# Keys pooled by VectorE and GpSimd instead of VectorE alone, the last kv part halved, and two steps moved

## Chip, cores, metric

One core of a Trainium2 chip runs the kernel as one program. The metric is the device time of one execution in microseconds, the median of several. The profile is of one execution of the same program.

## The reference, cut to what matters

Three stages follow one another: attention of 12288 tokens over 768 pooled keys, then two feed-forward layers of width 2048. The change touches only how the keys come about and how the first queries are prepared.

```
kv_pool = kv.reshape(B, H // 4, 4, W // 4, 4, C).mean(axis=(2, 4))   # H 384, W 32, C 128
k = v = kv_pool.reshape(B, -1, C) @ w_sr                             # 768 keys
s = (q @ k.T) / sqrt(C);  a = softmax(s)                             # 12288 tokens
x = a @ v
x = relu(x @ w_in1) ** 2 @ w_out1
h = x @ w_in2;  g = P(h) / Q(h);  out = g @ w_out2
```

P is a cubic with the coefficients a, and Q is 1 + |b0| |h| + |b1| h^2.

## The kernel before, in words

All tensors lie transposed, with the 128 channels on the partitions. Numbers that go through fast matmuls are split into a high part (rounded to fp32r) and a low part (the rest), and a product is made of three matmuls: high by high, high by low, low by high. So q becomes qh and ql, the keys kh and kl, the values vh and vl.

**Loads.** SyncE's queue (L204 to L213) issues, in this order and without a wait between them: w_sr; 16 parts of kv into X, each of 6 of the 96 pooled rows (768 numbers in each of 128 partitions, 384 KB); the first two query chunks (256 KB each); and w_in1 (1 MB). Every part has its own semaphore. Later query chunks are issued inside a loop, each after GpSimd has made the low part of the chunk that it replaces.

**Pooling and keys.** VectorE waits for w_sr and scales it (L450). Then, for each kv part in order, it waits for the part's landing and sums blocks of 4 by 4 with one tensor_reduce (L470) into 48 columns of poolT. TensorE waits until the first 8 parts are pooled (the first half of the keys, a = 0), then makes the transposed keys (L606, into S[0]) and the values (L610, into OUTA), and behind them 6 matmuls whose result nobody reads (WARM, L617). Then it waits until all 16 parts are pooled and does the second half, a = 1. ScalarE rounds kh and vh from PSUM (L335, L337), and VectorE makes kl and vl from them (kv_lo, L457 and L460). kv_lo(0) stands in VectorE's order ahead of the 15th part; kv_lo(1) comes after the 16th part and after the first query chunk's high part (qh, L472). GpSimd makes the first ql (split_q, L245) after qh.

**First scores.** TensorE may start on the scores (L633) when kl is there for both halves (kl_rdy at 2), ident is there, and ql of chunk 0 is there. From here on the tiles of 128 tokens follow one another: scores, maximum (L495), exp (L357), reciprocal (L499), normalising by GpSimd (L260), transposing (L644), splitting of the transposed probabilities (L349, L511), and the product with the values (L658). The attention stage has 96 such tiles and the loop over them is written out by hand in steps of 8 tiles, with one order for each engine.

**The two layers.** After the attention stage the feed-forward layers run over 24 chunks of 512 tokens and 16 blocks of the width, 384 steps, again with a fixed order on each engine. Nothing in them is changed. TensorE's wait before them and the loads of their weights depend on the attention stage's progress.

**Who waits for whom around the change.** Every engine runs its instructions in the order of the code, so a wait holds up everything behind it on that engine. The part of VectorE's order that matters:

```
for b in range(KV_PARTS):
    if b == KV_PARTS - 2:
        kv_lo(0)
    dve.wait_ge(kv_in[b], 16)
    ...                                   # tensor_reduce of part b
dve.wait_ge(q_in[0], 16)
nc.vector.tensor_copy(qh[:, 0, :], qraw[:, 0, :]).then_inc(qh_rdy, 1)
...
kv_lo(1)
```

Of the kernel before, what the change touches and what calls it, by code (L numbers as in the profile page):

```python
# [20 lines left out]
F32 = mybir.dt.float32  # L21
F32R = mybir.dt.float32r
ALU = mybir.AluOpType
ACT = mybir.ActivationFunctionType
AX = mybir.AxisListType

P = 128
# [3 lines left out]
def build_program(nc, qT, kvT, w_sr, w_in1, w_out1, w_in2, w_out2, coef_a, coef_b, outT):  # L31
    C, N = qT.shape
    DFF = w_in1.shape[1]
    H, W, R = 384, 32, 4
    HP, WP = H // R, W // R
# [18 lines left out]
    H1_RING, H2_RING = 2, 4  # L54
    U_RING, W_RING, LN_RING, T_RING, R_RING, G_RING = 3, 4, 2, 6, 4, 4
    SCALE = 1.0 / float(C) ** 0.5
    KV_PARTS = 16
    WARM = 6
    Q_ONE = 1.0 + 1e-6
    assert C == P and N % (2 * T) == 0 and KEYS % P == 0 and HALF <= BANK and HALF % P == 0  # L60

    with ExitStack() as ctx:
# [6 lines left out]
        def sb(name, shape, dt, at=top):  # L69

            t = nc.alloc_sbuf_tensor_at(name, shape, dt, offset=at[0])
            n = 4
            for s in shape[1:]:
                n *= s
            at[0] += (n + 31) // 32 * 32
            assert at[0] <= base + ARENA, (name, at[0] - base)
            return t


        X = sb("X", [P, NCH * T], F32)  # L80
# [8 lines left out]
        atA, atB = [top[0]], [top[0]]  # L89
# [4 lines left out]
        qraw = sb("qraw", [P, 2, T], F32, atA)  # L94
        qh, ql = sb("qh", [P, 2, T], F32R, atA), sb("ql", [P, 2, T], F32R, atA)
        prob = sb("prob", [P, 2, 2, HALF], F32, atA)
        pnorm = sb("pnorm", [P, 2, KEYS], F32, atA)
        poolT = sb("poolT", [P, KEYS], F32, atA)
        wsr, wsr16 = sb("wsr", [P, C], F32, atA), sb("wsr16", [P, C], F32, atA)
        ident = sb("ident", [P, P], F32, atA)  # L100
        stat = sb("stat", [P, 5, 8], F32, atA)
        ub = sb("ub", [P, U_RING, T], F32, atB)
# [19 lines left out]
        def sem(name):  # L122
            return ctx.enter_context(nc.semaphore(name))


        kv_in = [sem(f"kv_in{i}") for i in range(KV_PARTS)]
        wsr_in, coef_in, wraw_in, wraw_free, wout_in = map(
            sem, ("wsr_in", "coef_in", "wraw_in", "wraw_free", "wout_in"))
        q_in = [sem("q_in0"), sem("q_in1")]
# [3 lines left out]
        pooled, wsr_rdy, k_mm, v_mm, kh_rdy, vh_rdy, kl_rdy, vl_rdy = map(  # L133
            sem, ("pooled", "wsr_rdy", "k_mm", "v_mm", "kh_rdy", "vh_rdy", "kl_rdy", "vl_rdy"))
# [11 lines left out]
        x2f_rdy = sem("x2f_rdy")  # L146
        hc_rdy, t2p_rdy = sem("hc_rdy"), sem("t2p_rdy")
        o_out = [sem("o_out0"), sem("o_out1")]
        pool_gate = sem("pool_gate")

        def need(eng, s, value):
# [48 lines left out]

        @block.sync
        def _(sp):
            rows = N // KV_PARTS
            sp.dma_start(wsr[:, :], w_sr).then_inc(wsr_in, 16)  # L204
            for b in range(KV_PARTS):
                sp.dma_start(X[:, b * rows:(b + 1) * rows], kvT[:, b * rows:(b + 1) * rows]).then_inc(kv_in[b], 16)
            for c in range(2):
                sp.dma_start(qraw[:, c, :], qT[:, c * T:(c + 1) * T]).then_inc(q_in[c], 16)
            sp.dma_start(wraw[:, :], w_in1).then_inc(wraw_in, 16)
            with sp.Fori(1, ITERS) as i:  # L210
                for c in range(2):
                    sp.wait_ge(ql_rdy, i * 2 + (c - 1))
                    sp.dma_start(qraw[:, c, :], qT[:, bass.ds(i * (2 * T) + c * T, T)]).then_inc(q_in[c], 16)  # L213
            sp.dma_start(ca[:, :], coef_a).then_inc(coef_in, 16)
            sp.dma_start(cb[:, :], coef_b).then_inc(coef_in, 16)
            sp.dma_start(wout1[:, :, :], w_out1.rearrange("(f p) d -> p f d", p=P)).then_inc(wout_in, 16)
            sp.wait_ge(wraw_free, W_PARTS)
            sp.dma_start(wraw[:, :], w_in2).then_inc(wraw_in, 16)
            sp.dma_start(wout2[:, :, :], w_out2.rearrange("(f p) d -> p f d", p=P)).then_inc(wout_in, 16)

            sp.wait_ge(ql_rdy, NCH - 1)
            sp.dma_start(qraw[:, 0, :], qT[:, 0:T]).then_inc(q_in[0], 16)
            for c in range(NCH):
                sp.wait_ge(o_rdy, c + 1)
                sp.dma_start(outT[:, c * T:(c + 1) * T], osb[:, c % 2, :]).then_inc(o_out[c % 2], 16)
            for c in range(2):
                sp.wait_ge(o_out[c], 16 * ITERS)
# [3 lines left out]
        def _(pool):  # L231
# [5 lines left out]
            pool.wait_ge(ident_z, 1)  # L237
            nc.gpsimd.affine_select(out=ident[:, :], in_=ident[:, :], compare_op=ALU.not_equal, fill=1.0,
                                    base=0, pattern=[[-1, P]], channel_multiplier=1).then_inc(ident_rdy, 1)

            def split_q(i, c):

# [52 lines left out]
            for s in range(STEPS):  # L295
# [3 lines left out]
                if chunk_end(t):  # L299
                    c = t // NF  # L300
# [5 lines left out]
                if in_b(t):  # L306
                    w = wb[:, t % W_RING, :]
# [22 lines left out]
        def _(act):  # L330
            nc.scalar.preload_act_table_set("natural_log_exp_and_others")

            for a in range(2):
                act.wait_ge(k_mm, a + 1)
                nc.scalar.activation(kh[:, a, :], S[0][:, a, :], ACT.Identity).then_inc(kh_rdy, 1)  # L335
                act.wait_ge(v_mm, a + 1)
                nc.scalar.activation(vh[:, a, :], OUTA[a][:, 0:HALF], ACT.Identity).then_inc(vh_rdy, 1)  # L337
# [110 lines left out]
        def _(dve):  # L448
            dve.wait_ge(wsr_in, 16)
            nc.vector.tensor_scalar(wsr16[:, :], wsr[:, :], 1.0 / (R * R), None, ALU.mult).then_inc(wsr_rdy, 1)  # L450

            hb = HP // KV_PARTS

            def kv_lo(a):

                dve.wait_ge(kh_rdy, a + 1)
                nc.vector.tensor_tensor(kl[:, a, :], S[0][:, a, :], kh[:, a, :].bitcast(F32),  # L457
                                        ALU.subtract).then_inc(kl_rdy, 1)
                dve.wait_ge(vh_rdy, a + 1)
                nc.vector.tensor_tensor(vl[:, a, :], OUTA[a][:, 0:HALF], vh[:, a, :].bitcast(F32),  # L460
                                        ALU.subtract).then_inc(vl_rdy, 1)

            for b in range(KV_PARTS):
                if b == KV_PARTS - 2:
                    kv_lo(0)
                dve.wait_ge(kv_in[b], 16)
                rows = hb * R * W
                src = X[:, b * rows:(b + 1) * rows].rearrange("c (h a w b) -> c h w a b", a=R, w=WP, b=R)
                dst = poolT[:, b * hb * WP:(b + 1) * hb * WP].rearrange("c (h w) -> c h w", w=WP)
                nc.vector.tensor_reduce(dst, src, AX.XY, ALU.add).then_inc(pooled, 1)  # L470
            dve.wait_ge(q_in[0], 16)
            nc.vector.tensor_copy(qh[:, 0, :], qraw[:, 0, :]).then_inc(qh_rdy, 1)  # L472

            def split_q(i, c):

# [117 lines left out]
        def _(pe):  # L593
# [8 lines left out]

            pe.wait_ge(wsr_rdy, 1)
            for a in range(2):
                pe.wait_ge(pooled, KV_PARTS // 2 * (a + 1))
                mm(S[0][:, a, :], wsr16[:, :], poolT[:, a * HALF:(a + 1) * HALF], start=True, stop=True)\  # L606
                    .then_inc(k_mm, 1)
                for k in range(3):
                    key = (3 * a + k) * P
                    last = mm(OUTA[a][:, k * P:(k + 1) * P], poolT[:, key:key + P], wsr16[:, :],  # L610
                              start=True, stop=True)
                last.then_inc(v_mm, 1)
                if a == 0:


                    for _ in range(WARM):
                        mm(PT[0], wsr16[:, :], poolT[:, 0:HALF], start=True, stop=True)  # L617
# [123 lines left out]
```

## Time and profile before

| What | us |
|---|---|
| median of three runs | 1535.47 (1534.92 to 1535.79) |
| the profiled execution, its time | 1534.64 |
| the profiled execution, its span | 1532.7 |
| PE busy | 1485.9 (97%) |
| DVE busy | 1436.5 (94%) |
| ACT busy | 1381.1 (90%) |
| POOL busy | 1193.8 (78%) |

The span runs from the first to the last instruction of the profile; the execution's own time has 1.9 us more around it. PE is TensorE, DVE is VectorE, ACT is ScalarE, POOL is GpSimd, and SPq is SyncE's queue of DMA issues. L470 is line 470 of the kernel before. In the 40 slices of the page a slice is 38.3 us, so everything up to the first scores lies in the first slice. Times in a timeline count from the start of the span.

### The profile page before, as it was taken

The numbers are of one execution on the slowest core, as the hardware profiler recorded it, in microseconds if no ns is written. First come the engines' busy times: TensorE is split into PE (matmuls) and PEld (weight loads), VectorE is DVE, ScalarE is ACT, GpSimd is POOL, SyncE is SP. The second block draws the span as 40 slices with busy tenths as digits, with TensorE's granted clock in tenths as the row PEclk, the third lists the DMA queues.
The fourth block names the chain that finished last, engine by engine and source line by source line (L and its number), as shares of the span: only waits on it lengthen the run. The fifth ranks groups of instructions, "written<-read, shape, count | busy, mean of one in ns | idle before, by whom it ended". The sixth has DMA issues, their size and how long they took to land.

```text
span 1532.7 us, 20320 instructions
## 1 busy us (share of the span) xinstructions
PE 1485.9 (97%) x5452; PEld 967.6 (63%) x5452; DVE 1436.5 (94%) x2534; ACT 1381.1 (90%) x2614; POOL 1193.8 (78%) x1176
## 2 busy tenths in 40 slices
PE   5999999999999999999999999999999999999976
PEld 4899999755665666566656666656665566566642
DVE  7888888539999999999999999999999999999998
ACT  2777777679999999999999999999999999999997
POOL 1544444379888889888888888888988888888887
PEclk9999999999999999999999999999999999999998
DMA  5000003000000000000000000000000000000000
GB/s 221 22 27 21 27 21 110 0 1 1 8 7 8 1 8 7 8 1 7 8 8 7 1 8 8 7 1 7 8 8 1 8 8 7 7 1 8 7 7 7
DMA packets 11223, 24.39 MB, mean 16 GB/s; under 512 B 1408, under 2 KB 1536, under 8 KB 10880
## 3 DMA queue, kind: packets, MB, share of 16 engines
q1 hardware_dynamic: 11136, 23.40, 4.5%
q8 instruction: 33, 0.54, 0.2%
q14 instruction: 54, 0.44, 0.1%
HBM read 17.11 MB, written 6.29 MB: 15 GB/s over the span
## 4 chain that ended last, share of the span: by engine, by line
PE 86%; DVE 5%; ACT 3%; POOL 3%; issue 1%; DMA 1%; SPq 0%; POOLq 0%; ACTq 0%
PE psum L713 19%; PE psum L702 19%; PE psum L598 11%; PE psum L599 10%; PE psum L600 10%; PE psum L658 6%; PE psum L633 6%; PE psum L644 4%; DVE tb L531 1%; DVE tb L537 1%; DVE tb L554 1%; DVE psum L542 1%; POOL tb L316 1%; POOL wb L318 1%; DMA X<-kvT 1%
## 5 line engine op out<-in xcount | busy, mean ns | idle before, releaser
L318 POOL TENSOR_TENSOR wb<-wb,ub 128x512 f32<-128x512 f32 x384 | 495.8, 1291 | 31.3
L702 PE MATMUL psum<-tb,wout 128*128 128x512 f32 x768 | 396.3, 598 | 18.2 <-DVE tb L583 16.4
L713 PE MATMUL psum<-g,wout 128*128 128x512 f32 x768 | 392.6, 593 | 1.9 <-POOL g L324 1.0
L310 POOL TENSOR_SCALAR wb<-ub,babs 128x512 f32<-128x512 f32 x384 | 295.6, 770 | 106.4 <-ACT ub L417 106.4
L418 ACT ACTIVATE tb<-psum,ca 128x512 f32<-128x512 f32 x384 | 310.8, 809 | 0.0
L598 PE MATMUL psum<-x2h,win2h 128*128 128x512 f32 x384 | 294.9, 768 | 2.9 <-POOL x2l L303 2.9
L548 DVE TENSOR_TENSOR tb<-tb,psum 128x512 f32<-128x512 f32 x366 | 248.3, 679 | 38.2 <-ACT tb L418 38.2
L537 DVE SCALAR_TENSOR_TENSOR tb<-tb,ca,psum 128x512 f32<-128x512 f32 x365 | 269.9, 739 | 0.0
L531 DVE SCALAR_TENSOR_TENSOR tb<-tb,ca,psum 128x512 f32<-128x512 f32 x364 | 268.2, 737 | 1.4 <-ACT psum L443 0.8
L429 ACT ACTIVATE lnb<-wb 128x512 f32<-128x512 f32 x384 | 255.7, 666 | 4.4 <-POOL wb L318 4.1
L417 ACT ACTIVATE ub<-psum 128x512 f32<-128x512 f32 x384 | 239.1, 623 | 22.3 <-PE psum L600 16.8
L713 PEld LDWEIGHTS psum<-g,wout 128*128 128x128 f32 x768 | 145.4, 190 | 178.8 <-issue 168.4
L437 ACT ACTIVATE r<-psum 128x512 f32<-128x512 f32 x384 | 242.6, 632 | 9.1 <-PE psum L600 9.0
L443 ACT ACTIVATE psum<-lnb 128x512 f32<-128x512 f32 x384 | 247.9, 645 | 2.8 <-DVE tb L571 0.6
L542 DVE SCALAR_TENSOR_TENSOR psum<-wb,psum 128x512 f32<-128x512 f32 x364 | 249.7, 686 | 0.0
L554 DVE SCALAR_TENSOR_TENSOR tb<-psum,tb 128x512 f32<-128x512 f32 x364 | 248.1, 682 | 0.0
L324 POOL TENSOR_TENSOR g<-r 128x512 f32<-128x512 f32 x192 | 199.9, 1041 | 17.8 <-ACT r L437 17.8
L260 POOL TENSOR_SCALAR pnorm<-prob,stat 128x768 f32<-128x768 f32 x96 | 87.2, 908 | 144.0 <-DVE stat L499 143.9
L702 PEld LDWEIGHTS psum<-tb,wout 128*128 128x128 f32 x768 | 144.0, 190 | 62.7 <-DVE tb L583 27.5
L598 PE MATMUL psum<-x1h,win1h 128*128 128x512 f32 x384 | 157.6, 410 | 0.1
L349 ACT ACTIVATE pth<-psum 128x384 fp32r<-128x384 f32 x192 | 84.0, 489 | 76.2 <-PE psum L644 75.9
L599 PE MATMUL psum<-x2l,win2h 128*128 128x512 f32 x384 | 152.4, 397 | 0.0
(72 smaller groups left out, 2327.3 us busy)
## 6 DMA issues: line engine op xcount, KB each, us to landing
qraw<-qT SPq DMA_DIRECT2D x25, 256.0 KB, 2.6
X<-kvT SPq DMA_DIRECT2D x16, 384.0 KB, 7.6
outT<-osb SPq DMA_DIRECT2D x24, 256.0 KB, 2.0
wraw<-w_in SPq DMA_DIRECT2D x2, 1024.0 KB, 10.5
wsr<-w_sr SPq DMA_DIRECT2D x1, 64.0 KB, 1.8
wout<-w_out SPq DMA_DIRECT2D x2, 0.5 KB, 8.1
ca<-coef_a SPq DMA_DIRECT2D x1, 2.0 KB, 2.2
cb<-coef_b SPq DMA_DIRECT2D x1, 1.0 KB, 2.1
```

The lines of the kernel that those rows point to most:

```text
L310: nc.gpsimd.tensor_scalar(w, u, babs[:, 1:2], babs[:, 0:1], ALU.mult, ALU.add).then_inc(v_rdy, 1)
L318: nc.gpsimd.tensor_tensor(w, w, u, ALU.mult).then_inc(w_rdy, 1)
L418: nc.scalar.activation(tb[:, t % T_RING, :], h2(t), ACT.Identity, bias=ca[:, 2:3], scale=ca[:, 3:4]).then_inc(t1_rdy, 1)
L429: nc.scalar.activation(lnb[:, t % LN_RING, :], wb[:, t % W_RING, :], ACT.Ln, bias=Q_ONE).then_inc(ln_rdy, 1)
L531: nc.vector.scalar_tensor_tensor(out=y, in0=y, scalar=ca[:, 0:1], in1=r, op0=ALU.add, op1=ALU.mult).then_inc(y_rdy, 1)
L537: nc.vector.scalar_tensor_tensor(out=p, in0=p, scalar=ca[:, 1:2], in1=h2(t), op0=ALU.add, op1=ALU.mult).then_inc(t3_rdy, 1)
L542: nc.vector.scalar_tensor_tensor(out=r, in0=wb[:, t % W_RING, :], scalar=Q_ONE, in1=r, op0=ALU.add, op1=ALU.mult).then_inc(e_rdy, 1)
L554: nc.vector.scalar_tensor_tensor(out=y, in0=h2(t), scalar=-2.0, in1=y, op0=ALU.add, op1=ALU.mult).then_inc(g2_rdy, 1)
L598: mm(out, lh, rh, start=start, stop=False)
L599: mm(out, lh, rl, start=False, stop=False)
L702: mm(ACC2, wout2[:, f, :], tb[:, t % T_RING, :], start=(f == 0), stop=(f == NF - 1))\
L713: mm(ACC1, wout1[:, f, :], g1[:, t % G_RING, :], start=(f == 0), stop=(f == NF - 1))\
```

## The change

The kv rows are cut into 17 parts: 15 of 6 pooled rows as before and two of 3. Parts 4 and 10 (counted from 0) are pooled by GpSimd with four additions each, with a wait on its own semaphore between them; VectorE leaves them out. kv_lo(0) stands behind the last pooling of VectorE. The high part of the first query chunk is made by ScalarE, between its work on the first and the second half of the keys. TensorE waits for the poolings of both engines. Three scratch tiles are added.

```diff
--- before.py
+++ after.py
@@ -54,9 +54,13 @@
     H1_RING, H2_RING = 2, 4
     U_RING, W_RING, LN_RING, T_RING, R_RING, G_RING = 3, 4, 2, 6, 4, 4
     SCALE = 1.0 / float(C) ** 0.5
-    KV_PARTS = 16
+    KV_ROWS = [6] * 15 + [3] * 2
+    KV_PARTS = len(KV_ROWS)
+    KV_AT = [sum(KV_ROWS[:b]) for b in range(KV_PARTS)]
     WARM = 6
+    POOL_PARTS = (4, 10)
     Q_ONE = 1.0 + 1e-6
+    assert sum(KV_ROWS) == HP
     assert C == P and N % (2 * T) == 0 and KEYS % P == 0 and HALF <= BANK and HALF % P == 0
 
     with ExitStack() as ctx:
@@ -97,6 +101,8 @@
         pnorm = sb("pnorm", [P, 2, KEYS], F32, atA)
         poolT = sb("poolT", [P, KEYS], F32, atA)
         wsr, wsr16 = sb("wsr", [P, C], F32, atA), sb("wsr16", [P, C], F32, atA)
+        sum2, sum1 = sb("sum2", [P, 6 * 2 * W], F32, atA), sb("sum1", [P, 6 * W], F32, atA)
+        sumh = sb("sumh", [P, 6 * WP * 2], F32, atA)
         ident = sb("ident", [P, P], F32, atA)
         stat = sb("stat", [P, 5, 8], F32, atA)
         ub = sb("ub", [P, U_RING, T], F32, atB)
@@ -146,6 +152,7 @@
         x2f_rdy = sem("x2f_rdy")
         hc_rdy, t2p_rdy = sem("hc_rdy"), sem("t2p_rdy")
         o_out = [sem("o_out0"), sem("o_out1")]
+        pooled_p, pool_sum = sem("pooled_p"), sem("pool_sum")
         pool_gate = sem("pool_gate")
 
         def need(eng, s, value):
@@ -200,10 +207,10 @@
 
         @block.sync
         def _(sp):
-            rows = N // KV_PARTS
             sp.dma_start(wsr[:, :], w_sr).then_inc(wsr_in, 16)
             for b in range(KV_PARTS):
-                sp.dma_start(X[:, b * rows:(b + 1) * rows], kvT[:, b * rows:(b + 1) * rows]).then_inc(kv_in[b], 16)
+                cols = slice(KV_AT[b] * R * W, (KV_AT[b] + KV_ROWS[b]) * R * W)
+                sp.dma_start(X[:, cols], kvT[:, cols]).then_inc(kv_in[b], 16)
             for c in range(2):
                 sp.dma_start(qraw[:, c, :], qT[:, c * T:(c + 1) * T]).then_inc(q_in[c], 16)
             sp.dma_start(wraw[:, :], w_in1).then_inc(wraw_in, 16)
@@ -237,6 +244,24 @@
             pool.wait_ge(ident_z, 1)
             nc.gpsimd.affine_select(out=ident[:, :], in_=ident[:, :], compare_op=ALU.not_equal, fill=1.0,
                                     base=0, pattern=[[-1, P]], channel_multiplier=1).then_inc(ident_rdy, 1)
+
+            for n, b in enumerate(POOL_PARTS):
+                h0, hb = KV_AT[b], KV_ROWS[b]
+                pool.wait_ge(kv_in[b], 16)
+                x4 = X[:, h0 * R * W:(h0 + hb) * R * W].rearrange("c (h a w) -> c h a w", a=R, w=W)
+                s2 = sum2[:, 0:hb * 2 * W].rearrange("c (h a w) -> c h a w", a=2, w=W)
+                s1 = sum1[:, 0:hb * W]
+                s1h = s1.rearrange("c (h w) -> c h w", w=W)
+                s1b = s1.rearrange("c (n b) -> c n b", b=R)
+                sh = sumh[:, 0:hb * WP * 2].rearrange("c (n b) -> c n b", b=2)
+                dst = poolT[:, h0 * WP:(h0 + hb) * WP]
+                nc.gpsimd.tensor_tensor(s2, x4[:, :, 0:2, :], x4[:, :, 2:4, :], ALU.add).then_inc(pool_sum, 1)
+                pool.wait_ge(pool_sum, 3 * n + 1)
+                nc.gpsimd.tensor_tensor(s1h, s2[:, :, 0, :], s2[:, :, 1, :], ALU.add).then_inc(pool_sum, 1)
+                pool.wait_ge(pool_sum, 3 * n + 2)
+                nc.gpsimd.tensor_tensor(sh, s1b[:, :, 0:2], s1b[:, :, 2:4], ALU.add).then_inc(pool_sum, 1)
+                pool.wait_ge(pool_sum, 3 * n + 3)
+                nc.gpsimd.tensor_tensor(dst, sh[:, :, 0], sh[:, :, 1], ALU.add).then_inc(pooled_p, 1)
 
             def split_q(i, c):
 
@@ -331,6 +356,9 @@
             nc.scalar.preload_act_table_set("natural_log_exp_and_others")
 
             for a in range(2):
+                if a == 1:
+                    act.wait_ge(q_in[0], 16)
+                    nc.scalar.activation(qh[:, 0, :], qraw[:, 0, :], ACT.Identity).then_inc(qh_rdy, 1)
                 act.wait_ge(k_mm, a + 1)
                 nc.scalar.activation(kh[:, a, :], S[0][:, a, :], ACT.Identity).then_inc(kh_rdy, 1)
                 act.wait_ge(v_mm, a + 1)
@@ -449,8 +477,6 @@
             dve.wait_ge(wsr_in, 16)
             nc.vector.tensor_scalar(wsr16[:, :], wsr[:, :], 1.0 / (R * R), None, ALU.mult).then_inc(wsr_rdy, 1)
 
-            hb = HP // KV_PARTS
-
             def kv_lo(a):
 
                 dve.wait_ge(kh_rdy, a + 1)
@@ -461,15 +487,14 @@
                                         ALU.subtract).then_inc(vl_rdy, 1)
 
             for b in range(KV_PARTS):
-                if b == KV_PARTS - 2:
-                    kv_lo(0)
+                if b in POOL_PARTS:
+                    continue
+                h0, hb = KV_AT[b], KV_ROWS[b]
                 dve.wait_ge(kv_in[b], 16)
-                rows = hb * R * W
-                src = X[:, b * rows:(b + 1) * rows].rearrange("c (h a w b) -> c h w a b", a=R, w=WP, b=R)
-                dst = poolT[:, b * hb * WP:(b + 1) * hb * WP].rearrange("c (h w) -> c h w", w=WP)
+                src = X[:, h0 * R * W:(h0 + hb) * R * W].rearrange("c (h a w b) -> c h w a b", a=R, w=WP, b=R)
+                dst = poolT[:, h0 * WP:(h0 + hb) * WP].rearrange("c (h w) -> c h w", w=WP)
                 nc.vector.tensor_reduce(dst, src, AX.XY, ALU.add).then_inc(pooled, 1)
-            dve.wait_ge(q_in[0], 16)
-            nc.vector.tensor_copy(qh[:, 0, :], qraw[:, 0, :]).then_inc(qh_rdy, 1)
+            kv_lo(0)
 
             def split_q(i, c):
 
@@ -602,7 +627,9 @@
 
             pe.wait_ge(wsr_rdy, 1)
             for a in range(2):
-                pe.wait_ge(pooled, KV_PARTS // 2 * (a + 1))
+                parts = [b for b in range(KV_PARTS) if KV_AT[b] < HP // 2 * (a + 1)]
+                pe.wait_ge(pooled, sum(b not in POOL_PARTS for b in parts))
+                pe.wait_ge(pooled_p, sum(b in POOL_PARTS for b in parts))
                 mm(S[0][:, a, :], wsr16[:, :], poolT[:, a * HALF:(a + 1) * HALF], start=True, stop=True)\
                     .then_inc(k_mm, 1)
                 for k in range(3):
```

## Rows read from the trace of the kernel before

**Rows 1.** The page: busy tenths of three engines and granted clock, 40 slices.

```profile
PE   5999999999999999999999999999999999999976
...
DVE  7888888539999999999999999999999999999998
...
PEclk9999999999999999999999999999999999999998
```

**Rows 2.** The chain that ended last, 17.5 to 24.5 us: start, us, what.

```profile
8.01 10.03 DMA X<-kvT
18.04 0.02 issue
18.06 0.95 DVE poolT L470
19.01 0.47 DVE kl L457
19.48 0.46 DVE vl L460
19.94 1.73 DVE poolT L470 x2
21.67 0.04 issue
21.72 0.93 PE psum L606 x2
22.64 0.02 issue
22.66 0.50 ACT kh L335
23.16 0.02 issue
23.19 0.57 DVE kl L457
23.76 0.04 issue
```

**Rows 3.** Timeline of DVE, single poolings and the idle times' end: start us, us, what.

```profile
9.28 0.95 DVE L470 TENSOR_REDUCE poolT<-X 128x48 f32<-128x768 f32 x1
...
13.15 0.95 DVE L470 TENSOR_REDUCE poolT<-X 128x48 f32<-128x768 f32 x1
...
15.12 0.96 DVE L470 TENSOR_REDUCE poolT<-X 128x48 f32<-128x768 f32 x1
...
17.07 0.95 DVE L470 TENSOR_REDUCE poolT<-X 128x48 f32<-128x768 f32 x1
...
8.35 10.66 DVE L470 TENSOR_REDUCE poolT<-X 128x48 f32<-128x768 f32 x11 [0.58 <-DMA X<-kvT]
```

**Rows 4.** Issue of the last kv part: SPq's timeline, then DMA issues of 8.98 to 9.2 us.

```profile
8.99 0.48 SPq L206 DMA_DIRECT2D X<-kvT  x1
...
X<-kvT SPq DMA_DIRECT2D x1, 384.0 KB, 11.0
```

**Rows 5.** The same of the first query chunk, 9.505 to 9.6 us.

```profile
9.51 0.44 SPq L208 DMA_DIRECT2D qraw<-qT  x1
...
qraw<-qT SPq DMA_DIRECT2D x1, 256.0 KB, 11.2
```

**Rows 6.** PE's timeline, 13 to 23.9 us, and one form of DVE by its line.

```profile
13.29 1.62 PE L606 MATMUL psum<-poolT,wsr 128*128 128x384 f32 x2 [13.29 <-DVE poolT L470]
...
15.98 4.17 PE L617 MATMUL psum<-poolT,wsr 128*128 128x384 f32 x12
...
L457 DVE TENSOR_TENSOR kl<-psum,kh x2: 548/553/558, 18.9 to 23.2; 128x384 fp32r<-128x384 f32 x2
```

**Rows 7.** POOL's timeline, 0.7 to 30 us.

```profile
1.19 0.29 POOL L238 TENSOR_SCALAR_AFFINE_SELECT ident<-ident 128x128 f32<-128x128 f32 x1 [0.24 <-POOL ident L236]
22.08 1.27 POOL L245 TENSOR_TENSOR ql<-qraw,qh 128x512 fp32r<-128x512 f32 x1 [20.60 <-DVE qh L472]
```

**Rows 8.** Copies of 128x512 from SBUF: ACT by L371, then DVE's timeline at qh.

```profile
L371 ACT ACTIVATE win1h<-wraw x2: 617/620/622, 37.4 to 39.8; 128x512 fp32r<-128x512 f32 x2
...
21.58 0.41 DVE L472 CAST qh<-qraw 128x512 fp32r<-128x512 f32 x1
```

**Rows 9.** Who waited for DMA in the whole span: us in total, times, longest.

```profile
DVE poolT L470 <- DMA X<-kvT: 2.6, 2, 2.1
DVE wsr L450 <- DMA wsr<-w_sr: 2.6, 1, 2.6
```

**Rows 10.** Windows: us, busy of PE, PEld, DVE, ACT, POOL, then PEclk, DMA, GB/s.

```profile
26.50:29.90 3.40, 1.60 (x8) 1.27 (x9) 1.62 (x7) 1.81 (x4) 1.23 (x2) 1.00 0.00 0
29.90:33.30 3.40, 3.40 (x16) 3.31 (x15) 2.60 (x7) 1.86 (x4) 1.81 (x2) 0.50 0.27 77
33.30:36.70 3.40, 3.14 (x21) 2.82 (x21) 3.16 (x10) 2.75 (x7) 1.00 (x2) 1.00 0.00 0
```

**Rows 11.** DVE's timeline: the maximum of three tiles following one another.

```profile
29.69 0.95 DVE L495 TENSOR_REDUCE stat<-psum 128x1 f32<-128x768 f32 x1
...
32.90 0.96 DVE L495 TENSOR_REDUCE stat<-psum 128x1 f32<-128x768 f32 x1 [0.36 <-PE psum L633]
...
35.37 0.95 DVE L495 TENSOR_REDUCE stat<-psum 128x1 f32<-128x768 f32 x1
```

**Rows 12.** DMA issues of the page: KB each, us to landing (w_sr has 64 KB).

```profile
wsr<-w_sr SPq DMA_DIRECT2D x1, 64.0 KB, 1.8
```

## The prediction

> **What bounds the kernel now.** I began with the page's slices [rows 1]: PE stands at 9 tenths from the second slice to the last but two, so 37 of 40 slices belong to a steady state that this change doesn't touch. The change lives in the first slice, where PE has 5 and DVE 7 tenths. There the chain of waits is the view to read [rows 2]. It shows what sets the start of the first scores: a kv transfer lands at 18.04, its pooling follows, then kl and vl of the first half (0.47 + 0.46), then the last two poolings (1.73), and only then PE's keys of the second half at 21.72, kh, kl, and the scores at 23.80. Everything later hangs on that 23.80.
>
> Next I asked whether VectorE or the transfers set the pace. A pooling takes 0.95, but eleven in a row, from 8.35 to 19.01, take 10.66, or 0.97 each [rows 3]. So VectorE waits a few hundredths for nearly every part: **the transfers set the pace, and VectorE has no backlog**. The last part is issued at 8.99 and lands 11.0 later, at 19.99 [rows 4]. Its pooling could start at 20.0; it ends at 21.67 [rows 2], because two low parts of 0.93 together stand ahead of the last two poolings.
>
> **The change, part by part.**
>
> *Two parts go to GpSimd.* VectorE loses the poolings that began at 9.28 and 15.12 [rows 3]. That frees twice 0.95 of an engine that would only wait for the next landing, so I take nothing for it. GpSimd is idle then (it waits 20.60 for qh [rows 7]). Its four additions write 384, 192, 96 and 48 numbers in each partition, 720 together. Its 512-column subtraction takes 1.27, or 2.48 ns each, which makes 1.79; the three waits for its own result cost at most 0.24 each by the gap before its mask instruction [rows 7]. That is 2.5. The other end: if an addition doesn't shrink with its size, it is 4 x 1.27 + 3 x 0.24 = 5.8. I take 2.5, since the 128-column instruction of 0.29 [rows 7] shows that short ones are short. Due is part 4 at the end of the eighth pooling: the keys of the first half start at 13.29 [rows 6], and 9.28 + 2.5 is 11.8. Part 10 is done at 15.12 + 2.5 = 17.6, where about 20.9 is enough. Cost: 0. If the cover is gone, see the slow rival.
>
> The first row shows GpSimd at 2.48 ns for a number of a two-input operation, and a part needs 720 of them against 0.95 for VectorE's single instruction. The Trainium skill, GPSIMD Engine Reference, section "Engine selection", says that elementwise work with two inputs is about twice as slow on GpSimd and sends reductions along the free dimension to VectorE; by that rule the change moves work to the wrong engine, and with the page's 4497 ns for 2048 numbers the four additions would be 1.6 us, an estimate. The trace agrees with the order of size.
>
> *The low parts of the first half move behind the last pooling, and the last part comes in two.* The pooling of the 15th part then starts when it lands, one spacing of 0.99 (17.07 to 18.06 [rows 2, 3]) ahead of the last landing, at 19.03, and ends at 19.98. The half parts have 384 numbers; the nearest row with 384 is kl with 0.55 [rows 6]. Back to back, instructions of DVE overlap by about 0.09 (0.55 of work takes 0.47 or 0.46 of the chain, and twice 0.95 takes 1.73 [rows 2]). So the halves start at 19.89 and 20.35, and the last ends at 20.90 instead of 21.67: **a gain of 0.76**. Without the cut, the whole last part would start at 20.00 and end at 20.96, so the cut itself brings 0.06. The bound on the good side: if the 15th part is out of the way sooner, the last half ends 0.02 + 0.55 after the landing at 19.99, at 20.56, a gain of 1.1. On the other side one more transfer, and halves in runs of half the length, may delay the last landing; at 0.5 for a half part by the stream's pace, a landing at up to 20.33 costs nothing. One more issue takes 0.48 of SPq [rows 4], while the queue runs 11 us ahead of the landings [rows 4, 5]: 0.
>
> *What is late next?* PE's keys start at 20.95, kh at 21.90 (0.95 later, as before) and kh is ready at 22.40. The low parts of the first half now stand in front of kl of the second on VectorE: 20.83 to about 21.84, which ends before 22.40, so they are covered by PE and ScalarE, by 0.6. kl of the second half is ready at 22.99 instead of 23.76.
>
> *The first query's high part by ScalarE.* The chunk lands at 9.51 + 11.2 = 20.7 [rows 5]. ScalarE copies such a block in 0.62 against 0.41 by VectorE [rows 8]: 20.7 to 21.35. Queued behind it is kh of the second half, wanted at 21.90: cover 0.55. GpSimd's ql starts 0.09 after and takes 1.27, so it is ready at 22.7, ahead of kl at 22.99. Had it stayed on VectorE it would have stood in the same order as the low parts. Cost 0, cover 0.3.
>
> *WARM.* PE's dummy matmuls end at 20.15 [rows 6], now 0.8 ahead of the keys instead of 1.56, so they are never in the way. Their start hangs on the first eight parts and doesn't move.
>
> **Sum.** The first scores start at 23.80 - 0.76 = 23.05. Nothing later waits for a transfer: the only waits for DMA by a computing engine are VectorE's at the head, for w_sr and for kv [rows 9], so the shift is carried to the end. The profiled execution took 1534.64 and would take 1533.9; it lies 0.83 below the median of 1535.47, and on the median the forecast is 1534.7. A measurement of this kernel can tell about 0.2% (3.1 us) from no change, and 0.76 is a quarter of that: **no measurable change**.
>
> **The rivals.**
>
> *The clock falls elsewhere or not at all.* Right after the start, TensorE's granted clock was 0.50 (1.2 GHz) from 29.90 to 33.30 behind a stretch with 1.60 of 3.40 busy, and 1.00 (2.4 GHz) before and after [rows 10]. The step from one tile's maximum to the next was 3.21 in the low stretch and 2.47 behind it [rows 11], so one such stretch costs about 0.75. If the new start avoids it, the time is 1535.47 - 0.76 - 0.75 = 1534.0 (chance 0.12); if it meets one more, 1535.5 (chance 0.06). The Trainium skill, TensorE: Matmul & The Clock Gate, section on the clock gate, says that the monitor doesn't restart with the kernel, so that the same kernel can meet it at different points. By that the low stretch would differ from one execution to the next; no row so far shows a second execution.
>
> *The query comes late.* ScalarE would hold kh back if the chunk landed more than 0.55 later than 20.7, or if its copy took longer. Each tenth beyond is a tenth lost: about 1535.0 with a landing at 21.5. Chance 0.05; the queue's landings have been regular.
>
> *GpSimd is too slow (ends slower).* It decides at the first half: PE needs part 4. The keys and WARM take 20.15 - 13.29 = 6.86, so a pooling of x on GpSimd lets the second half start no sooner than 9.28 + x + 0.15 + 6.86 (0.15 lies between the eighth pooling's end at about 13.14 and PE's start at 13.29). That passes 21.72 of today at x = 5.43. The upper end above, 5.8, gives 0.4 slower, 1535.8; to be slower by over 3.1 it takes 8.5. For it speaks that half of the additions read scattered pairs, which no row shows; against it the short instruction of 0.29. Chance 0.04.
>
> *The additional transfer is not hidden.* The 64 KB of w_sr took 1.8 to land alone [rows 12], of which 0.16 is the data at the stream's pace (384 KB in 0.97). If 1.6 were added to the last landing, it would be at 21.6, the pooling's end at 22.2 and the time 1536.0. Sixteen transfers that landed one spacing apart speak against it. Chance 0.03.
>
> **How the numbers follow.** The forecast, with its bounds, has 0.70. The range reaches down to the case without a low stretch and the better bound (1534.0 - 0.4, less 0.5 since runs reach 0.55 below the median) and up to the two slow cases: 1533.1 to 1536.1. Faster by over 0.2% would need over 3.1, four times the sum; slower as well, only GpSimd at 8.5 does it: 0.03 and 0.03. Within 0.2%: 0.94.
>
> **What would show it.** In the profile after: DVE idle for about 0.97 at parts 4 and 10; GpSimd's four additions together about 2.5; the last half pooling ending near 20.9 and PE's L606 starting near 20.95, kh near 21.9; ScalarE's qh ending near 21.35; the first scores near 23.05, waiting for kl and not for ql. Wrong I am if the first scores start elsewhere by over 0.3, if PE waits for GpSimd's poolings, or if the start is earlier and the end is not.

## The result, and the profile after

Over 22 runs each, the kernel after the change takes 1532.92 us (1531.79 to 1534.12) and the kernel before 1535.14 (1534.16 to 1536.73). The ratio is 0.9984 with a 95% interval of 0.9979 to 0.999, so the change makes the kernel faster by about 2.2 us, and the interval excludes both no change and the 0.76 that the forecast summed up. The median lies 0.2 below the low end of the range. The forecast's own words were "no measurable change", within 0.2%: the change is indeed that small, but 22 runs of each kernel are enough to tell it from none.

The first view to compare is the chain that ended last, 17.5 to 24.5 us, of the kernel after (start, us, what):

```profile
8.95 10.49 DMA X<-kvT
19.45 0.02 issue
19.47 1.88 DVE poolT L496 x3
21.35 0.04 issue
21.40 0.93 PE psum L633 x2
22.32 0.02 issue
22.35 0.50 ACT kh L363
22.85 0.02 issue
22.87 0.57 DVE kl L483
23.44 0.04 issue
23.48 1.14 PE psum L660 x5
```

Against [rows 2], kl and vl are gone from between the poolings, and the last 6 rows and both halves follow one another in 1.88. The scores start at 23.48, only 0.32 ahead of 23.80. But this execution's transfers were late: its last whole part landed at 19.45 (8.95 + 10.49 is its issue and flight). The same part landed at 19.01 before, by its issue and its flight there:

```profile
8.50 0.45 SPq L206 DMA_DIRECT2D X<-kvT  x1
...
X<-kvT SPq DMA_DIRECT2D x1, 384.0 KB, 10.5
```

From that landing to the keys of the second half it is 1.95 now and 2.70 before (21.72 - 19.01): a gain of 0.75. The forecast had 0.76, and its 23.05 for the first scores becomes 23.49 with transfers that are 0.44 late.

Timelines of the kernel after, POOL, ACT and PE in the head (start us, us, what, idle before and who ended it):

```profile
9.74 0.99 POOL L258 TENSOR_TENSOR sum<-X 128x384 f32<-128x384 f32 x1 [8.26 <-DMA X<-kvT]
10.81 0.59 POOL L260 TENSOR_TENSOR sum<-sum 128x192 f32<-128x192 f32 x1
11.48 0.35 POOL L262 TENSOR_TENSOR sumh<-sum 128x96 f32<-128x96 f32 x1
11.91 0.27 POOL L264 TENSOR_TENSOR poolT<-sumh 128x48 f32<-128x48 f32 x1
```

```profile
21.19 0.63 ACT L361 ACTIVATE qh<-qraw 128x512 fp32r<-128x512 f32 x1 [4.11 <-DMA qraw<-qT]
```

```profile
16.35 4.99 PE L644 MATMUL psum<-poolT,wsr 128*128 128x384 f32 x12
21.40 0.91 PE L633 MATMUL psum<-poolT,wsr 128*128 128x384 f32 x2
```

The four additions take 2.43 from 9.74 to 12.18, where 2.5 was put. ScalarE's copy ends at 21.82, 0.53 before kh (0.55). But the unread matmuls end at 21.34, 4.99 long in place of 4.17 [rows 6]: they are now only 0.06 ahead of the keys.

If the head gained 0.32 in this pair of executions and the spans differ by 1.5 (1532.7 and 1531.2), over 1.1 came later. DVE's maximum of the scores, one for each tile, tells where. First the same view as [rows 11] of the kernel after, then the 88 maxima from the ninth to the last by their line, of before and of after (first and last start):

```profile
29.37 0.95 DVE L520 TENSOR_REDUCE stat<-psum 128x1 f32<-128x768 f32 x1
31.74 0.95 DVE L520 TENSOR_REDUCE stat<-psum 128x1 f32<-128x768 f32 x1
34.01 0.95 DVE L520 TENSOR_REDUCE stat<-psum 128x1 f32<-128x768 f32 x1
```

```profile
L495 DVE TENSOR_REDUCE stat<-psum x88: 957/958/959, 47.1 to 287.4; 128x1 f32<-128x768 f32 x88
```

```profile
L520 DVE TENSOR_REDUCE stat<-psum x88: 956/958/959, 45.8 to 285.1; 128x1 f32<-128x768 f32 x88
```

The low clock of [rows 10] is missing: the steps are 2.38 and 2.27, where before they were 3.21 and 2.47, and the ninth maximum comes 22.3 behind the first scores instead of 23.3. And **the attention stage after that takes 239.4 instead of 240.3**, though the change has no line in it. Tile by tile the two traces differ once in 8 tiles: the step into a new turn of the loop is 2.86 throughout after the change, and 3.17 the first time and 2.89 to 2.92 each later time before it. Together these are 0.7 of the 0.9. From the last maximum (287.4 and 285.1) to the end of the span, 0.7 was lost again in this pair; two profiles of the kernel before differ by 1.1 there.

The late step is the one behind the 16th maximum; its cause lies two tiles earlier. Look at DVE's reciprocal of the 14th tile and at the normalisation by POOL that waits for it. Before, DVE and then POOL:

```profile
64.53 0.15 DVE L499 RECIPROCAL stat<-stat 128x1 f32<-128x1 f32 x1
```

```profile
65.33 0.91 POOL L260 TENSOR_SCALAR pnorm<-prob,stat 128x768 f32<-128x768 f32 x1 [1.08 <-DVE stat L499]
...
66.37 0.43 PE L644 MATMUL psum<-ident,pnorm 128*128 128x128 f32 x2
```

After, the same:

```profile
63.17 0.15 DVE L524 RECIPROCAL stat<-stat 128x1 f32<-128x1 f32 x1
```

```profile
63.61 0.91 POOL L285 TENSOR_SCALAR pnorm<-prob,stat 128x768 f32<-128x768 f32 x1 [0.71 <-DVE stat L524]
```

From the reciprocal's start to the normalisation's start it is 0.80 before and 0.44 after, and 0.44 is also the value at the tiles around it in either kernel. GpSimd is idle and its input is there, yet it starts 0.36 late, and PE's transposes (66.37) after it. The delay comes again at every eighth tile with 0.10. The 22nd tile of before, DVE and then POOL, 0.54 apart:

```profile
86.88 0.15 DVE L499 RECIPROCAL stat<-stat 128x1 f32<-128x1 f32 x1
```

```profile
87.42 0.91 POOL L260 TENSOR_SCALAR pnorm<-prob,stat 128x768 f32<-128x768 f32 x1 [0.82 <-DVE stat L499]
```

One step closer, the trace has a record for GpSimd's semaphore instruction ahead of the normalisation. The other semaphore that it looks at was last raised at 64.28, by the transposes; the register instruction ahead of it ended at 64.75; it starts at 65.16, 0.41 later, where its like takes 0.04 elsewhere in the loop. So GpSimd's own instruction came late. What the change does to GpSimd there is only that 8 more instructions stand ahead of its loop.

An instruction transfer moves too. In the DMA view of 58 to 62.5 us the kernel after has one on queue 14; before has none there, and its own comes in 65.5 to 67 us, near the late tile. After, then before:

```profile
q14 instruction: 1, 0.01, 0.6%
```

```profile
q14 instruction: 1, 0.01, 1.3%
```

The Trainium skill, Runtime: NRT & Kernel Launch, section "Instruction fetch mechanics", says that an engine's instructions are fetched in blocks ahead of use, strictly in sequence, that crossing from one block to the next is mostly hidden, and that a taken branch whose target lies outside the blocks held ends in a stall. The trace fits this in part: with 4, 8 and 16 more instructions of GpSimd ahead of the loop this transfer starts at 62.20, 60.84 and 53.59 instead of 66.26, so it belongs to a place in GpSimd's code. But it starts 1.1 behind the late instruction, so it isn't what that instruction waited for. From 67.5 to 288 us queue 14 has no transfer at all, and the 0.10 comes back in every turn. That the delay is a fetch is therefore not shown.

### The profile page after: what moved, and what is told of

Its sections match the earlier page's. It is cut to its first block, busy times and chain, and to the rows that moved or that the text cites. A ratio compares the mean times of both kernels' runs of the same rounds, so it can differ in the third digit from the quotient of the medians.

```text
span 1531.2 us, 20329 instructions
## 1 busy us (share of the span) xinstructions
PE 1485.2 (97%) x5452; PEld 966.3 (63%) x5452; DVE 1434.3 (94%) x2532; ACT 1383.3 (90%) x2615; POOL 1200.9 (78%) x1184
## 4 chain that ended last, share of the span: by engine, by line
PE 83%; DVE 8%; ACT 3%; POOL 3%; issue 2%; DMA 1%; SPq 0%; POOLq 0%; ACTq 0%
PE psum L740 19%; PE psum L729 18%; PE psum L623 10%; PE psum L625 10%; PE psum L624 10%; PE psum L685 6%; PE psum L660 6%; PE psum L671 4%; DVE tb L556 2%; DVE tb L579 2%; DVE tb L562 2%; DVE psum L567 2%; DMA X<-kvT 1%; POOL tb L341 1%; POOL wb L343 1%
## 5 line engine op out<-in xcount | busy, mean ns | idle before, releaser
L445 ACT ACTIVATE ub<-psum 128x512 f32<-128x512 f32 x384 | 239.6, 624 | 21.6 <-PE psum L625 14.7
L625 PE MATMUL psum<-x2h,win2l 128*128 128x512 f32 x384 | 152.2, 396 | 0.0
L625 PE MATMUL psum<-x1h,win1l 128*128 128x512 f32 x384 | 152.2, 396 | 0.0
```

Of the source, the lines that this page charges most:

```text
L625: return mm(out, ll, rh, start=False, stop=stop)
```

## The experiments

Theories: **L**, the attention stage's gain is placement of TensorE's code, that is, where its loop lies in the engine's instruction stream; **G**, placement of GpSimd's code; **V**, VectorE's poolings or code; **N**, noise of single executions; **C**, the low clock belongs to the head of one kernel; **W**, the unread matmuls end last. All kernels ran 11 times beside 33 runs of the kernel before, the first four kernels on one chip, the next four on a second and the last four on a third, so a difference is taken to the 33 runs on the same chip. The ratio's interval is 0.0009 to either side, or 1.4 us: no difference below about 1.4 is clear by its time alone. So the times support groups of kernels, and what decides on a mechanism are the distances in the traces: 0.80 or 0.44 repeats to 0.01, the scores behind the last landing to 0.03. The stretch of the maxima repeats to 0.3 among kernels with the same distance.

The columns are: the kernel's median and that of the kernel before beside it, their difference, then from the one profile of each kernel the distance from the reciprocal's to the normalisation's start, the time from the ninth maximum to the 96th, and the first scores' start behind the last landing of kv, all in us.

| Kernel | median, before's | difference | reciprocal to normalisation, 14th tile | maxima 9 to 96 | scores behind last landing |
|---|---|---|---|---|---|
| before again | 1534.53, 1534.44 | +0.09 | 0.80 | 240.3 | 3.79 |
| PE wait | 1534.31, 1534.44 | -0.13 | 0.81 | 240.4 | 3.81 |
| kv_lo late | 1533.87, 1534.44 | -0.57 | 0.80 | 240.2 | 3.11 |
| after, VectorE pools | 1533.57, 1534.44 | -0.87 | 0.80 | 240.1 | 3.37 |
| before, GpSimd + 8 | 1534.35, 1535.14 | -0.79 | 0.44 | 239.3 | 3.78 |
| after again | 1533.61, 1535.14 | -1.53 | 0.44 | 239.4 | 2.98 |
| after, 3 unread | 1533.86, 1535.14 | -1.28 | 0.44 | 239.4 | 2.98 |
| after, VectorE pools, + 8 | 1532.91, 1535.14 | -2.23 | 0.44 | 239.3 | 2.98 |
| kv_lo late, GpSimd + 8 | 1533.91, 1535.66 | -1.75 | 0.44 | 239.6 | 3.12 |
| before, GpSimd + 4 | 1534.56, 1535.66 | -1.10 | 0.44 | 239.6 | 3.81 |
| after, + 8 | 1533.23, 1535.66 | -2.43 | 0.44 | 239.4 | 2.99 |
| after, no cut | 1533.75, 1535.66 | -1.91 | 0.44 | 239.4 | 3.12 |

**The kernel before again** (no edit).

> The kernel before, unchanged, for a second profile of it. The measured gain was 2.2 us (1535.14 to 1532.92 by the medians of 22 runs each), three times the 0.76 of the sum, and the two first profiles differ in three places: the start of the scores (0.32), a low granted clock at 29.9 to 33.3 us in the profile of before alone (1.04), and a difference of 0.04 to 0.31 that comes back once in every 8 tiles of the attention stage (0.88 in all); 0.6 was lost again in the two layers. Theory L (the rest of the gain is how the program lies in TensorE's instruction stream): this profile again has steps of 2.90 us at every eighth tile and 3.17 at the 16th, as the first one. Theory N (noise of single executions): the steps are 2.86 here too, or somewhere in between. Theory C (the low clock belongs to the head of this kernel): a low stretch within the first 45 us again. Time: within 0.05% of before in every theory.

The steps are 3.17 and 2.91 to 2.93: N falls. There is no low clock in the first 45 us, and the ninth maximum is 22.3 behind the first scores, as after the change: C falls too.

**One more instruction ahead of TensorE's loop.**

```diff
             pe.wait_ge(ident_rdy, 1)
+            pe.wait_ge(wsr_rdy, 1)
```

> The kernel before with one more wait of TensorE, on a semaphore that has long been reached, ahead of its loop; TensorE's code ahead of the loop then has 119 instructions, as after the change, instead of 118. Theory L: the step at every eighth tile falls from 2.90 to 2.86 and the one at the 16th from 3.17 to 2.86, some 0.7 to 0.9 us by the end of the attention stage, and the time falls by 0.5 to 0.9 us. Theory N: no difference in the steps that the unchanged kernel doesn't show as well, and the time is that of before within 0.2 us. The start of the first scores stays at 23.8 in both.

Steps 3.20 and 2.89 to 2.93. L falls.

**kv_lo(0) late, alone.**

```diff
-                if b == KV_PARTS - 2:
-                    kv_lo(0)
...
             nc.vector.tensor_copy(qh[:, 0, :], qraw[:, 0, :]).then_inc(qh_rdy, 1)
+            kv_lo(0)
```

> The kernel before with one part of the change alone: the low parts of the first half (kv_lo(0)) behind the last pooling; no split, no pooling by GpSimd, first qh still by VectorE. Forecast's mechanism: the last pooling starts at its landing and the first scores start 0.70 us earlier than in an execution of before with the same landings; time 0.7 us less. Rival (the gain is in the other parts, such as the poolings that VectorE no longer does): 0.3 us or less. Theory L adds nothing here, as TensorE's code is that of before.

The scores start 3.11 behind the last landing instead of 3.79 to 3.81: 0.69, and the time falls by 0.57, which its interval doesn't tell from none. By the trace this one move is 0.69 of the head's 0.75.

**After the change, VectorE pools everything.**

```diff
-    POOL_PARTS = (4, 10)
+    POOL_PARTS = ()
```

> The kernel after the change, but VectorE pools all 17 parts and GpSimd none. Forecast's mechanism (the transfers set the pace, VectorE has no backlog): the last pooling ends within 0.1 us of where it does after the change in relation to the last landing, and the time is that of after the change within 0.2 us, some 2.2 below before. Rival (the poolings by GpSimd do bring the rest of the gain, as they let VectorE catch up): the time lies 0.5 us or more above that of after the change, the last pooling ends over 0.5 us later behind the last landing.

This run told most, and neither expectation held whole. The last pooling ends as close behind the last landing as after the change (0.85 and 0.84), as the forecast had it; but the time is 0.87 below before and not 2.2, as the rival had it. The steps of 2.93 and 3.21 are back, and with them the 0.80. So the attention stage's gain does hang on the additions' being there, or on VectorE's code being shorter. It also showed W at work; its PE timeline, then DVE's:

```profile
15.96 5.67 PE L644 MATMUL psum<-poolT,wsr 128*128 128x384 f32 x12
21.46 0.81 PE L633 MATMUL psum<-poolT,wsr 128*128 128x384 f32 x2
```

```profile
17.07 3.84 DVE L496 TENSOR_REDUCE poolT<-X 128x48 f32<-128x768 f32 x5
```

The pooling is done at 20.91, and the keys start at 21.46, 0.5 later than a start right behind the pooling, since the unread matmuls take 5.67 here. The first scores lose 0.4 by it (3.37 against 2.98). In the three traces the unread matmuls take 4.17, 4.99 and 5.67 because they go over from a spacing of 0.64 to one of 0.32 at a different moment.

**Eight instructions more ahead of GpSimd's loop, nothing else.**

```diff
                                     base=0, pattern=[[-1, P]], channel_multiplier=1).then_inc(ident_rdy, 1)
+            for _ in range(16):
+                pool.wait_ge(ident_z, 1)
```

> The kernel before with 16 waits of GpSimd on a semaphore that is long reached, two to an instruction, so 8 more instructions of GpSimd ahead of its loop, as many as the four additions twice. Theory G (the 0.9 us of the attention stage come from where GpSimd's loop lies in its instruction stream, not from anything the additions compute): the step at every eighth tile falls from 2.90 to 2.86 and the one at the 16th from 3.17 to 2.86, the 95 tiles' stretch from the ninth maximum to the last falls from 240.3 to 239.4, and the time is 0.7 to 0.9 us below before. Rival V (it is VectorE's shorter code or its two poolings fewer): the steps stay at 2.90 and 3.17 and the time is that of before. In the first pair of profiles GpSimd's semaphore instruction of the 16th tile ended 0.41 us after the register instruction ahead of it in before and 0.04 after the change. The start of the first scores stays at 23.8.

G holds by the trace; the time, 0.79 lower, is as forecast by G, but its interval reaches up to no change. DVE's reciprocal, POOL's normalisation and the 88 maxima of this kernel:

```profile
64.82 0.15 DVE L501 RECIPROCAL stat<-stat 128x1 f32<-128x1 f32 x1
```

```profile
65.26 0.91 POOL L262 TENSOR_SCALAR pnorm<-prob,stat 128x768 f32<-128x768 f32 x1 [0.72 <-DVE stat L501]
```

```profile
L497 DVE TENSOR_REDUCE stat<-psum x88: 956/957/959, 47.4 to 286.7; 128x1 f32<-128x768 f32 x88
```

0.44 in place of 0.80, and 239.3 in place of 240.3, by waits that compute nothing. By the last tile 1.0 has been gained. The late semaphore instruction that the expectation puts at the 16th tile is that of the 14th tile's normalisation.

**The kernel after again** (no edit).

> The kernel after the change, unchanged, for a second profile and a time beside the others. Theory G: all eight-tile steps at 2.86 again. If the 2.86 was chance of one execution, 2.90 or more appears. Time about 2.2 us below before. A low granted clock in the first 45 us may or may not appear (so far: one profile of before with, one without, that of after without, three edits with); where it does, the first nine maxima take 1.0 us longer.

All steps into a new turn are 2.86 or 2.87, again without a low clock in the head. The gain in time is 1.53 here, where 2.2 was expected; both lie within one interval.

**Three unread matmuls.**

```diff
-    WARM = 6
+    WARM = 3
```

> The kernel after the change with 3 unread matmuls instead of 6. After the change the keys of the second half started at 21.40, 0.06 behind the end of the unread matmuls (21.34) and 0.05 behind the last pooling (21.34); without GpSimd's poolings at 21.46, 0.55 behind the last pooling (20.91) and right behind the unread matmuls, whose end moves with the moment at which the clock rises (16.26 to 19.34 in the profiles). Theory W (the unread matmuls, which the forecast put at no cost, now end last in some executions): the keys of the second half start 0.05 behind the last pooling in every execution, and the time is 0.1 to 0.4 us less than after the change. Rival: with fewer of them TensorE's clock is lower when the scores start and the head takes 1 us or more longer.

Undecided. The keys started 0.05 behind the last pooling (21.36 to 21.41), but in this execution, whose matmuls reached the spacing of 0.32 early, six would have been done by then as well. The time (1533.86 against 1533.61 with six) shows no gain. No clock loss is seen: the ninth maximum is 22.3 behind the first scores.

**VectorE pools, GpSimd has 8 instructions of waits instead.** The edits of the fourth and fifth run together.

> The kernel after the change without GpSimd's poolings (VectorE does all 17), but with the 8 instructions of waits in GpSimd's stream in their place. Theory G with the forecast's mechanism: steps at 2.86, time that of after the change within 0.2 us, so the additions by themselves are worth nothing. Rival V: steps at 2.92 and 3.2 as in the run without the waits, time about 0.9 us above after the change.

Everything of the gain is there without GpSimd pooling anything. Its 88 maxima:

```profile
L522 DVE TENSOR_REDUCE stat<-psum x88: 957/958/960, 45.6 to 285.0; 128x1 f32<-128x768 f32 x88
```

That is the 239.3 of the table, with the scores 2.98 behind the last landing. The time, 1532.91, isn't within the 0.2 of the expectation, but can't be told from the kernel after beside it (1533.61). V falls: against the fourth run only GpSimd's 8 waits were added, and VectorE does all the poolings in both.

**kv_lo(0) late and 8 more instructions.** The edits of the third and fifth run together, on the kernel before.

> The kernel before with kv_lo(0) behind the last pooling and 8 more instructions (16 waits) of GpSimd ahead of its loop, nothing else of the change. Theory G with the forecast's mechanism: the two effects add up, 0.8 at the start and 1.0 in the attention stage, so the time is 1.6 to 2.2 us below before, as much as the whole change (1.5 to 2.2). Rival: the cut of the last part, the additions or ScalarE's qh bring something that is missing here, and the time stays 0.5 us or more behind the whole change's gain. The scores start some 3.1 behind the last landing (after the change 2.98).

The two effects together give 1.75, within the 1.6 to 2.2 expected, so these two small edits stand for the whole change as far as the times can tell.

**Four instructions instead of eight.**

```diff
+            for _ in range(8):
+                pool.wait_ge(ident_z, 1)
```

> The kernel before with 4 more instructions (8 waits) of GpSimd ahead of its loop, half of those that took the steps from 2.90 to 2.86. If placement counts and there is one place in the loop that must not fall on a boundary, the steps are either all 2.90 or all 2.86; if each instruction ahead of the loop helped a little, they are at 2.88. Time: 0.9 us below before or the same, accordingly.

All steps 2.85 to 2.87: it is one place that must be avoided, not a small gain by each instruction. The stretch of 88 maxima is 239.6, here as in the run with kv_lo late and 8 more, 0.2 to 0.3 above the others; where that lies wasn't followed up.

**The kernel after with 8 more.** The fifth run's edit on the kernel after.

> The kernel after the change with 8 more instructions (16 waits) of GpSimd ahead of its loop, 44 in all instead of 36. Theory G as a matter of position: the delay moves to another place of the loop; whether it costs there depends on whether GpSimd has slack at that place. So the steps at every eighth tile may stay at 2.86 or rise again to 2.90, and the stretch of 95 tiles lies between 239.3 and 240.4. A rise would show that the gain of the change can be lost again by any edit of GpSimd's code. If more instructions always helped, it would fall below 239.3.

2.86 and 2.87 again: no further gain, and no loss.

The traces of these runs also show that the place moves and is not gone. The gap ahead of one of the loop's 40 instructions is 5 to 6 ns longer than ahead of its like, in each turn behind the first: ahead of the 34th in the kernel before (116 against 110 ns), of the 30th with 4 more (73 against 67), of the 26th with 8 more (49 against 44), and of the 18th with 16 more (49 against 44), exactly 4, 8 and 16 places earlier. In the kernel before the instruction just ahead of it, the 33rd, is the late one (0.13 instead of 0.04, and 0.41 in the first turn). In the three others the instruction just ahead is one that waits for another engine anyway. That such a wait hides the delay is a reading and wasn't tested; a padding that puts another instruction there might bring the delay back.

**The last part whole.**

```diff
-    KV_ROWS = [6] * 15 + [3] * 2
+    KV_ROWS = [6] * 16
```

> The kernel after the change with the last part whole (16 parts of 6 rows). Forecast's step: the last pooling ends 0.97 behind the last landing instead of 0.85 to 0.91, but the last landing is not delayed by one more transfer; the cut is worth 0.06 or less, so the time is that of after the change within 0.2 us. Rival: the cut matters by 0.3 us or more. The start of the scores stands some 3.05 behind the last landing, in place of 2.98.

The scores start 3.12 behind the last landing with the part whole and 2.98 to 2.99 with the cut. But the last transfer then comes sooner: in the kernel after, the halves landed 0.52 and 0.52 apart (19.45, 19.97, 20.50), 1.05 for what took 0.98 whole (19.20 to 20.18 in this run). By these distances the cut brings 0.06 net, too little for the times to show.

## Why the forecast was wrong, by its own steps

The forecast of 1534.7 was 1.8 too high. Of this 0.3 is its starting point, the median of three runs (1535.47), where 22 runs gave 1535.14. The other 1.5 is gain that the sum didn't have.

- *Two parts to GpSimd: 2.5 long, no gain.* The duration was right (2.43), and what the additions compute is worth nothing (eighth run). The price of 0 was wrong all the same: their **code**, 8 instructions ahead of the loop, was worth 0.9 in the attention stage. The step counted each instruction by its time and its queue, not by its place in the stream.
- *Low parts behind the last pooling and the cut: 0.76.* Right: 0.75 from the last whole part's landing, of which the move is 0.69 and the cut 0.06.
- *ScalarE's qh: no cost, cover 0.55.* Right, 0.53.
- *The first scores at 23.05; wrong if elsewhere by over 0.3.* They started at 23.48, so this sign of being wrong came up, but for late transfers and not for the path behind them.
- *WARM: "so they are never in the way".* Wrong. Their length was taken from one trace; with six of them it runs from 4.17 to 5.76, and in the run where VectorE pools everything they cost the first scores 0.4.
- *"Nothing later waits for a transfer ..., so the shift is carried to the end."* **This step failed.** It rested on the data transfers alone [rows 9]. The absence of waits for data carries the shift to the end, but it doesn't say that nothing else changes there. In the attention stage GpSimd was late once a turn of its loop, PE waited for it, and the change happened to take that away: 0.9 to 1.0 of the 2.2. The change wasn't made for this, so this part of the gain is luck of placement. The row that told of the delay was in the trace of before: the normalisation that starts 0.80 behind the reciprocal instead of 0.44.
- *The clock as a rival: 0.75 per low stretch.* The mechanism is real, its size was 1.0 (23.3 against 22.3 to the ninth maximum). It appeared in 5 of the 14 profiles, all five from 5.6 to 6.2 us behind the first scores: in the first of before, with TensorE's wait, kv_lo late, VectorE pooling, and with GpSimd + 8. None of the seven profiles with both the early start and the new placement had one; whether that is luck remains open. If it is not, the clock is a third part of the gain, up to 0.7 (five of the other seven profiles had a stretch of 1.0). The mean granted clock of the executions doesn't support fewer low stretches in all: 0.9969 over the 22 of the kernel after, 0.9968 to 0.9971 over the groups of 33 of the kernel before, where one such stretch of 3.4 us counts 0.001. It doesn't say where in an execution they lay.

The parts add up by the groups of the table: start alone -0.57 and -0.87, placement alone -0.79 and -1.10, mean 0.72 and 0.95, sum 1.67. The seven measurements that have both (with the first comparison's 2.22) lie between 1.28 and 2.43, mean 1.91. The rest of 0.2 lies below what such times can tell, so they neither need a third part nor rule it out. That the placement decides on the 0.36 and 0.10 is shown by the traces: all five kernels without more instructions of GpSimd have the delay, all that were given 4 or more haven't.

## What to carry to other kernels

An edit ahead of a loop can change the loop without a line in it: before crediting a gain or loss to the work that was added, run the old kernel with as many idle instructions in the same place. To find such a delay, compare one producer-consumer distance over all turns of the loop; one value in every turn that stands out, with the engine idle and its input there, points to the instruction's own lateness. And a serial head that follows a stream of transfers gained here what was taken from between the last landing and the consumer (0.69 by one move); freeing an engine that kept up with the stream brought nothing.

## What the runs showed of the hardware that was not expected

- In GpSimd's loop of 40 instructions the one at a certain place in the code started 0.36 late the first time round and 0.10 late each later time. 4, 8 or 16 more instructions ahead of the loop took both away and moved the place by as many instructions.
- The stream of kv parts has a gap between the third and the fourth landing in every profile, of 1.2 to 2.0 where 0.97 is the usual distance. The prediction's "sixteen transfers that landed one spacing apart" overlooked it (1.5 in the first profile). The last landing lies between 19.88 and 20.56 in the 14 profiles, so from one execution to the next the first scores move by more than the cut of the last part is worth.
- From the first matmul of the two layers' inputs (L598) to the last, profiles of one and the same kernel differ by 0.6 (1219.1 and 1219.8 for the kernel before), which is why the later part of a single pair of traces can't be credited to an edit of the head.
